# Token counts read ahead of the masks, second slot ids read earlier, and thirteen product widths instead of seven

## What was changed

Three edits. In stage one, VectorE's product of a group's counts with its one-hot rows, which increments `before_taken`, leaves `place` for a function of its own, `take_before`, and is called after `copy_state` and ahead of the next masks. In stage two, `take_second_slots`, which makes the second width's slot ids and increments the semaphore that its scatters wait for, is called after the fourth of an expert's sixteen results instead of after the last. `SIZES` has thirteen widths instead of seven, so that the tree has fourteen leaves instead of eight.

```diff
--- before.py
+++ after.py
@@ -19,7 +19,7 @@
 ROW = X_ID + 2
 NA, NB, CB = 3, 2, 96
 WA, WB = NA * C, NB * CB
-SIZES = [256, 272, 288, 304, 320, 336, 384]
+SIZES = [256, 264, 272, 280, 288, 296, 304, 312, 320, 328, 336, 352, 384]
 SLOTS, RAWS, PARTS = 4, 8, 2
 CHUNKS = 8
 GROUPS = 2 * CHUNKS
@@ -856,12 +856,16 @@
                 dve.reciprocal(x_nat[:, first:last, X_ID + 1:X_ID + 2], denom[:, 1, first:last].unsqueeze(2)
                                ).then_inc(gate_made, 1)
 
-            def place(r):
+            def take_before(r):
 
                 first, last = ROUTED[r]
                 dve.wait_ge(before_made, r + 1)
                 dve.tensor_tensor(mine[:, first:last, :], before_ps[r], onehot[:, first:last, :], ALU.mult
                                   ).then_inc(before_taken, 1)
+
+            def place(r):
+
+                first, last = ROUTED[r]
                 dve.wait_ge(before_taken, r + 1)
                 link(dve.tensor_reduce(l_max[:, first:last], mine[:, first:last, :], AX.X, ALU.add))
                 dve.tensor_copy(row_of[:, first:last], l_max[:, first:last]).then_inc(rows_made, 1)
@@ -875,20 +879,28 @@
                 dve.sem_inc(y_done[g], 2)
             for n in range(NCH):
                 copy_state(n)
+                for r, (first, last) in enumerate(ROUTED):
+                    if n == last + 1:
+                        take_before(r)
                 if n + 1 < NCH:
                     mask_scores(n + 1)
                 for r, (first, last) in enumerate(ROUTED):
                     if n == last:
                         pick_expert(r)
                         add_seen(r)
-                    if n == last + 1 or n == last == NCH - 1:
+                    if n == last + 1:
                         weigh(r)
                         place(r)
+                    if n == last == NCH - 1:
+                        take_before(r)
+                        place(r)
+                        weigh(r)
                 if n in w_split:
                     split_lo(w_split[n])
             pick_expert(len(ROUTED) - 1)
+            take_before(len(ROUTED) - 1)
+            place(len(ROUTED) - 1)
             weigh(len(ROUTED) - 1)
-            place(len(ROUTED) - 1)
             dve.wait_ge(total_made, 1)
             link(dve.tensor_tensor(held[:, :], total_ps, table[:, T_FIRST:T_SHARE], ALU.subtract))
             dve.tensor_copy(counts[:, 0:E], held[0:1, :]).then_inc(counted, 1)
@@ -957,8 +969,10 @@
                         dve.sem_inc(b_xs_made, NB)
                         dve.sem_inc(b_evicted, GROUPS)
                     split_lo(e * GROUPS + f + SLOTS)
-                    if f == DC - 1 and e > 0:
-                        scale_y1(e - 1)
+                    if f == DC - 1:
+                        if e > 0:
+                            scale_y1(e - 1)
+                        take_second_slots(e)
                 for d in range(DC):
                     if e * GROUPS + CHUNKS + 2 * d + SLOTS < W_UNITS:
                         split_lo(e * GROUPS + CHUNKS + 2 * d + SLOTS)
@@ -979,7 +993,6 @@
                         take_main_slots(e + 1)
                     if d == 1 and e == E - 1:
                         dve.sem_inc(xs_made, NA)
-                take_second_slots(e)
 
             for e in range(E):
                 count = dve.value_load(counts[0:1, e:e + 1], min_val=0, max_val=TOKENS)
```

## What the kernel has to compute

```python
scores = (q @ k.transpose(0, 1, 3, 2)) / sqrt(64)
ret = scores * where(rel >= 0, gamma ** rel, 0)        # per head
x = (ret @ v) laid out as (2304, 512)
logits = x @ w_gate                                    # (2304, 8)
expert = argmax(logits, 1); gate = softmax(logits)[expert]
slot = number of earlier tokens of the same expert     # capacity 576
h = relu(x_of_expert @ w1[e])                          # 512 -> 1024
y = h @ w2[e]                                          # 1024 -> 512
out[token] = gate * y[slot]
```

## Where the time went without the edit

| | before |
|---|---|
| time, median of 3 | 392.9 us |
| time of the profiled execution | 392.57 us |
| its span | 390.7 us |
| PE busy | 342.6 us (88%) |
| DVE busy | 219.3 us (56%) |
| ACT busy | 169.9 us (43%) |
| POOL busy | 146.8 us (38%) |
| first product of stage two | starts at 127.89 us |
| mean granted clock of the profiled execution | 0.954 |

### Profiler output for the unedited kernel

How to read it: one execution, slowest core, us unless ns; L and a number is a source line. 1 busy time by engine, 2 the same in 40 slices (tenths; PEclk the granted TensorE clock), 3 DMA queues, 4 the chain that set the end, 5 groups by cost and what they waited for, 6 DMA issues and landing times.

```text
span 390.7 us, 8696 instructions
## 1 busy us (share of the span) xinstructions
PE 342.6 (88%) x2881; PEld 320.3 (82%) x2882; DVE 219.3 (56%) x475; ACT 169.9 (43%) x333; POOL 146.8 (38%) x140
## 2 busy tenths in 40 slices
PE   5997959789786669976999999999999999999990
PEld 2997858778752669976999999999999998999980
DVE  1445656563651527644565576667667667577740
ACT  2343304122221426453446555556556555556630
POOL 3644636574255300523044132422523523501314
PEclk9899969898999969999899999999999999999997
DMA  8766958697352958943164454645545545540101
GB/s 312 285 240 242 317 201 288 228 322 254 113 198 89 334 195 293 337 153 137 70 210 162 141 163 160 219 136 198 201 149 207 200 150 196 177 152 2 61 1 54
DMA packets 23350, 73.71 MB, mean 189 GB/s; under 512 B 5642, under 2 KB 5642, under 8 KB 23312
## 3 DMA queue, kind: packets, MB, share of 16 engines
q1 hardware_dynamic: 15696, 57.40, 41.8%
q0 software_dynamic: 7328, 14.81, 11.0%
q10 hardware_dynamic: 288, 1.05, 0.7%
HBM read 63.79 MB, written 19.19 MB: 212 GB/s over the span
## 4 chain that ended last, share of the span: by engine, by line
PE 82%; issue 9%; DMA 3%; DVE 2%; ACT 1%; POOL 1%; POOLq 1%; ACTq 0%; DVEq 0%
PE bank L556 19%; PE bank L560 17%; PE bank L558 17%; PE bank L486 5%; PE bank L452 5%; PE bank L435 5%; PE bank L473 5%; PE bank L463 3%; PE bank L543 3%; PE bank L548 2%; DMA kv_raw<-in_kv 2%; DVE w_lo L807 1%; DMA x_gat<-x_rows,fetch_row 1%; ACT w_hi L677 1%; DMA x_rows<-x_nat,row_of 1%
## 5 line engine op out<-in xcount | busy, mean ns | idle before, releaser
L556 PE MATMUL bank<-m_hi,w_hi 128*128 x512 | 157.2, 307 | 15.8 <-issue 11.3
L558 PE MATMUL bank<-m_hi,w_lo 128*128 x512 | 154.1, 301 | 0.0
L560 PE MATMUL bank<-m_lo,w_hi 128*128 x512 | 154.0, 301 | 0.0
L556 PEld LDWEIGHTS bank<-m_hi,w_hi 128*128 128x128 f32 x512 | 97.5, 191 | 20.9 <-issue 20.7
L807 DVE TENSOR_TENSOR w_lo<-w_raw,w_hi 128x512 fp32r<-128x512 f32 x128 | 88.6, 692 | 38.4 <-ACT w_hi L677 38.2
L558 PEld LDWEIGHTS bank<-m_hi,w_lo 128*128 128x128 f32 x512 | 97.6, 191 | 0.0
L560 PEld LDWEIGHTS bank<-m_lo,w_hi 128*128 128x128 f32 x512 | 97.5, 190 | 0.0
L677 ACT ACTIVATE w_hi<-w_raw 128x512 fp32r<-128x512 f32 x128 | 80.3, 627 | 20.6 <-PE bank L560 19.6
L363 POOL DMA_INDIRECT x_gat<-x_rows,fetch_row x24 | 27.6, 1149 | 96.0 <-DVE slot_gate L910 88.4
L948 DVE SCALAR_TENSOR_TENSOR m_lo<-bank,m_hi 128x384 fp32r<-128x384 f32 x64 | 35.7, 557 | 48.7 <-ACT m_hi L731 48.7
L731 ACT ACTIVATE m_hi<-bank 128x384 fp32r<-128x384 f32 x64 | 31.5, 492 | 59.8 <-PE bank L560 59.8
(11 more groups left out here) (78 smaller groups left out, 340.2 us busy)
## 6 DMA issues: line engine op xcount, KB each, us to landing
w_raw<-in_weights SPq DMA_DIRECT2D x64, 512.0 KB, 3.3
qk_raw<-in_qk SPq DMA_DIRECT2D x18, 512.0 KB, 5.4
kv_raw<-in_kv SPq DMA_DIRECT2D x17, 512.0 KB, 6.2
out<-zeros SPq DMA_DIRECT2D x8, 576.0 KB, 6.4
x_gat<-x_rows,fetch_row POOLq DMA_INDIRECT x40, 3.8
out<-y_nat,slot_id POOLq DMA_INDIRECT x40, 2.7
mask<-in_mask ACTq DMA_DIRECT2D x1, 512.0 KB, 4.8
kv_raw<-in_kv ACTq DMA_DIRECT2D x1, 512.0 KB, 7.2
```

The lines of the kernel that those rows point to most:

```text
L556: pe.matmul(dst[:, 0:n], w_hi[slot][:, k, :], m_hi[:, row, cols].rearrange("p a n -> p (a n)"), start=(k == 0), stop=False)
L558: pe.matmul(dst[:, 0:n], w_lo[slot][:, k, :], m_hi[:, row, cols].rearrange("p a n -> p (a n)"), start=False, stop=False)
L560: last = pe.matmul(dst[:, 0:n], w_hi[slot][:, k, :], m_lo[:, row, cols].rearrange("p a n -> p (a n)"), start=False, stop=(k == DC - 1))
```

## Measured

Change in run time: +8.5%.

The changed kernel takes 427.6 us (median of 4 runs, 423.9 to 429.5) where the kernel before takes 393.43 us (median of 4): a ratio of 1.0854, 95% interval 1.075 to 1.0958. It is 34 us slower; the forecast was 19 us faster, with a chance of 2% for slower.

What follows compares the result with a forecast made beforehand. TensorE was taken to bound both stages. Gains of 14 us (stage one), 3.7 (end) and 3.2 (columns), less 1.5 for branches, made 19.4 us, so 373.5 us, between 367 and 381.

Steps and rivals of the forecast that it cites:

- the price of the tree: Stage two: every part passes one branch more, 32 in all at 64 to 132 ns, partly hidden, costing 1.5 to 2 us.
- the forecast's way to slower: Larger tree: one branch per expert takes 3.6 us for code fetch, adding 29 us, 402 us; slower by over 1%: 0.02.
- The columns' gain: Stage two: five experts get a leaf eight columns smaller, 0.65 us an expert, 3.2 us gained.
- Stage one: TensorE's 12.9 us of waits ahead of the state product nearly go, plus up to 7.5 us of clock; 14 us gained.
- The end: Last scatters: with early second-width slot ids the real ones start at about 381.8 instead of 385.47 us, 3.7 us gained.

## Afterwards

### Why the prediction was wrong

**The main cause: TensorE stopped for its own code.** The finer tree added six leaves, each with 96 weight loads and matmuls written out, inside the loop over the experts. With the seven old widths put back and the two other edits kept (counts taken ahead of the masks, second slot ids made earlier), the kernel took 373.31 us, and with the tree alone on top of the kernel before 445.19 us against 391.61. In the changed kernel the instruction queue fetched 32 blocks of 16 KB instead of 18, and TensorE stood idle ahead of products for 48.4 us with no engine to wait for, instead of 11.3; one branch took up to 5.78 us. That fetched code is what it stopped for is shown by a block of 348 matmuls that never runs: inside the loop it took the kernel from 373.31 to 808.94 us with 200 fetches, ahead of the loop to 383.71 us with 19.

The Trainium skill, "Runtime: NRT & Kernel Launch", section "Instruction fetch mechanics", says that the sequencer fetches code in blocks of 16 KiB over a DMA queue of its own, and that a taken branch to a target outside the blocks that it holds has to wait for a fetch. The traces agree: 0.52 MB in 32 transfers, and the stops stand at branches.

**The step that failed** was the price of the tree: 1.5 to 2 us for 32 more branches, "partly hidden behind queued matmuls", with nothing in the sum for the fetch of code. The longest branch in the trace of the kernel before, 3.6 us, entered only the forecast's way to slower: code fetch at one branch for each expert, 29 us, with a chance of 2% for slower. That mechanism was the right one; its chance and its size were too small. The trace had signs of it: in stage two the kernel before already had 9 fetches and stops of 6.17 and 3.21 us. What the tree cost is about 50 us. In the traces, stage two up to the last turn of y (the rows of an expert's result turned back) took 251.5 us with seven widths and 302.2 us in the changed kernel. Of these 50.7 us, 37.4 are idle time ahead of products (48.4 against 11.0) and 2.5 ahead of the turn of y (3.6 against 1.1). About 10 are left. Some 2 of them are branches less columns (below). For the others the granted clock points to where, though no run priced it alone: it was 0.75, 0.81 and 0.84 in the stretches with the stops (117 to 152, 152 to 207, 245 to 297 us) and 1.00 from 207 to 245 us and from 297 to 416 us; with seven widths it was 0.84 from 109 to 140 us and 1.00 from 140 to 180 us.

**The branches without fetches were mis-sized too.** With the same columns in both trees, three late experts, where no code was fetched, took 90.14 us with the thirteen widths instead of 88.50: 0.14 us a part, 4.4 us over all 32 parts by estimate, so hardly any of it was hidden. One more comparison over half of the unexecuted block, in the old tree, gave 90.11 us. The Trainium skill, "Advanced Engine Details and Errata", section "Control Flow Timing", puts a compare-and-branch at about 108 ns; the measured 0.14 us lies near it and decides.

**The columns' gain was right for one expert, and one expert too many was counted.** Seven widths picked near the counts, in a tree as small as before, took 87.53 instead of 88.50 us over the same three experts, as eight columns at 0.65 us an expert give. But the forecast's five experts included the second, whose count it read as 312. It is 313, over the new leaf, and its last part took 6.98 us before and 7.00 in the changed kernel. So about 2.6 us gained, not 3.2, stood against 4.4 us of branches: by this estimate the finer tree was a loss even without a fetch.

**Stage one was right in kind.** The forecast had TensorE's wait for the product with the one-hot rows nearly gone, and 14 us gained. The idle time ahead of the state product went from 12.9 us to 0.4 us, and the first product of stage two came 10.5 us earlier (117.39 instead of 127.89). In the trace with seven widths, where stage one is the same program, it came at 108.89, 19.0 us earlier. The forecast of 14 lies within this spread, which is too wide to confirm its size.

**The end was right.** The second width's scatters were to start earlier and free the real ones 3.7 us sooner. From the last turn of y to the end of the span there were 11.6 us before and 8.0 us with the early slot ids: 3.6 us. Together the two edits gave 16.5 us (389.8 to 373.31, medians), forecast 17.7.

**What stays open** is the rule of the fetches. Ten widths took 411.83 us with 28 fetches, half of the unexecuted block 392.91 us with 21, and the thirteen widths with the body of the second-width leaf, which never runs, taken out 415.74 us with 28. The fetches of the changed kernel end with the fourth expert; those of the whole unexecuted block, which is no longer than six leaves (699 instructions of TensorE's compiled program against 744), never end. Neither the loop's length alone nor the number of leaves orders these. Nor does each first visit of a leaf cost a stop: the fifth, sixth and eighth experts take leaves that were new, and nothing was fetched. That fetches pile up until the loop's code is held, and that the whole block falls outside what can be held along its jumps, would fit, but was only argued.

### What to carry to other kernels

A branch tree with unrolled bodies inside a loop can cost far more in code than in branches, as here, about 50 us against 4.4. Before adding leaves, look at the longest branch and at the instruction queue of the profile; if they already show fetches and stops of microseconds, weigh more stops of that size as a likely case and try the tree alone. A finer size step has to earn its extra branch (0.14 us a visit here) as well, so choose few widths near the sizes that occur, from the exact counts: one token more put an expert over its leaf. When one change holds several edits, measure each one alone; here two of them gave 4% and the third, alone, took 14%.

### What was not expected of the hardware

Small VectorE instructions of stage one, which take 0.18 us as a rule, sometimes took microseconds. In the changed kernel's timeline:

```profile
57.30 2.50 DVE L828 TENSOR_TENSOR l_dif<-logits,l_max 128x24 f32<-128x24 f32 x1
59.83 0.18 DVE L832 SCALAR_TENSOR_TENSOR ranked<-l_dif,table 128x24 f32<-128x24 f32 x1
60.05 0.18 DVE L834 TENSOR_REDUCE r_max<-ranked 128x3 f32<-128x24 f32 x1
60.26 3.00 DVE L835 TENSOR_TENSOR onehot<-ranked,r_max 128x24 bf16<-128x24 f32 x1
```

TensorE then waited for the one-hot rows, and behind the wait it ran more slowly (the granted clock was 0.87 from 50 to 68 us):

```profile
63.36 0.18 PE L497 MATMUL bank<-onehot,upper 128*128 128x24 bf16 x1 [4.37 <-issue]
...
65.56 2.07 PE L452 MATMUL bank<-q_sc,state 128*128 128x128 f32 x8
```

Eight such products, which take 1.16 us elsewhere in this trace, took 2.07. In the kernel before it was another instruction (2.57 us), and with seven widths three others took 1.07, 1.24 and 2.73 us. There TensorE stood idle ahead of the product with the one-hot rows (L497) for 1.8 us in all, in the changed kernel for 6.1. That is part of the 8.5 us between the first products of the two traces (108.89 and 117.39 us), though stage one is the same program. What holds these instructions was not tried.

Code that is never executed more than doubled this kernel's time: 373.31 to 808.94 us for 348 unexecuted matmuls inside a loop of 32 parts, while 168 of them took it to 392.91 us only.
